# Attention of a fused attention and experts kernel: the values of the group two back issued ahead of the turn of the group one back

### What is the reference?

```python
def _attn_ref(q, k, v, n_sink, window):            # B=2, H=8, S=768, D=64, n_sink=4, window=128
    scores = scale * np.matmul(q, k.transpose(0, 1, 3, 2))
    is_sink = pos[None, :] < int(n_sink)
    rel = pos[:, None] - pos[None, :]
    keep = is_sink | ((rel >= 0) & (rel < int(window)))
    scores = np.where(keep, scores, -1000000000.0)
    scores = scores - np.max(scores, axis=-1, keepdims=True)
    a = np.exp(scores)
    a = a / (np.sum(a, axis=-1, keepdims=True) + 1e-09)
    return np.matmul(a, v)

def _moe_ref(x, w_gate, w1, w2):                   # x is 1536 x 512, 8 experts, 1024 hidden
    ...                                            # P: gates from x @ w_gate, balanced in 8 rounds
    for e in range(E):
        out += P[:, e:e + 1] * (np.maximum(x @ w1[e], 0.0) @ w2[e])

def _moe2_ref(x, w_in, w_out):                     # 2048 hidden
    r = np.maximum(x @ w_in, 0.0)
    return (r * r) @ w_out
```

### Which lines change?

In the loop over groups, ACT's four exponentials stand together; before, the third and fourth stood between and behind the two halves of the turn. TensorE's values of group c - 2 (with the sinks' values and "normalise" where a tile ends) stand ahead of the turn of group c - 1; before, they stood behind it. POOL's "pack" goes with the turn, so it stands behind "normalise" too. The waits, the buffers and the amount of work are the same.

```diff
             exps = [("exp", T, HG * g + j) for j in range(HG)]
-            order.append(tuple(exps[0:2]))
+            order.append(tuple(exps))
             if later:
                 order.append(later.pop(0))
-            if c >= 1:
-                one, two = turn_pieces(*groups[c - 1])
-                order += [one, (exps[2],), two, (exps[3],)]
-            else:
-                order.append(tuple(exps[2:]))
             if later and T + 1 == NT:
                 order.append(later.pop(0))
             order += [(load,) for load in others.get(c, [])]
             if c >= 2:
                 order += value_pieces(*groups[c - 2])
+            if c >= 1:
+                order += turn_pieces(*groups[c - 1])
             if later and T + 1 < NT:
                 order.append(later.pop(0))
```

### What does the profiler show before the change?

One profiled execution on the slowest core, in us unless ns is written; L12 is line 12 of the kernel. 1 busy time (PEld: TensorE's weight loads), 2 busy tenths in 40 slices (PEclk: granted clock), 3 DMA queues, 4 the chain that ended last, 5 costly groups with the idle time before them and its releaser, 6 DMA issues.

```text
span 1415.6 us, 19499 instructions
## 1 busy us (share of the span) xinstructions
PE 1382.1 (98%) x7303; PEld 1217.4 (86%) x7303; DVE 787.5 (56%) x1515; ACT 519.3 (37%) x1152; POOL 502.8 (36%) x499
## 2 busy tenths in 40 slices
PE   6888999999999999999999999999999999999998
PEld 5666789898889889888988888888888988888887
DVE  5776466545555555455545545554555576566565
ACT  5765533333233323333333333333333355423321
POOL 3553433563223332332233224323332263432310
PEclk9999999999999999999999999999999999999999
DMA  6421011101001110010011001100101010110102
GB/s 139 109 64 24 27 49 30 31 30 45 31 30 31 45 31 30 30 46 30 31 35 40 31 30 35 40 30 31 45 31 30 16 46 16 46 44 30 31 0 90
DMA packets 72595, 55.92 MB, mean 40 GB/s; under 512 B 40240, under 2 KB 60720, under 8 KB 72496
## 3 DMA queue, kind: packets, MB, share of 16 engines
q1 hardware_dynamic: 72496, 54.62, 13.0%
HBM read 51.46 MB, written 3.15 MB: 39 GB/s over the span
## 4 chain that ended last, share of the span: by engine, by line
PE 92%; DVE 3%; ACT 1%; issue 1%; POOL 1%; DMA 1%; SPq 0%; DVEq 0%; ACTq 0%; POOLq 0%
PE bank L826 46%; PE bank L805 40%; PE bank L675 1%; PE bank L701 1%; PE bank L734 1%; PE bank L710 1%; DMA k_raw<-in_k 1%; DVE prob L1288 0%; PE bank L743 0%; DVE x_sum L1179 0%; POOL acc L1455 0%; ACT prob L1032 0%; DVE part L1203 0%; ACT hid_hi L1015 0%; DVE r_row L1148 0%
## 5 line engine op out<-in xcount | busy, mean ns | idle before, releaser
L1235 DVE SCALAR_TENSOR_TENSOR acc<-bank,gate,acc 128x512 f32<-128x512 f32 x336 | 252.0, 751 | 376.4 <-PE bank L826 376.4
L826 PE MATMUL bank<-dn_hi,hid_lo 128*128 128x512 f32 x960 | 381.0, 397 | 0.0
L826 PE MATMUL bank<-dn_lo,hid_hi 128*128 128x512 f32 x960 | 379.1, 395 | 0.0
L805 PE MATMUL bank<-x_hi,up_hi 128*128 128x384 f32 x1120 | 376.8, 336 | 1.7 <-ACT part L992 1.2
L805 PE MATMUL bank<-x_lo,up_hi 128*128 128x384 f32 x1120 | 377.0, 337 | 0.0
L826 PE MATMUL bank<-dn_hi,hid_hi 128*128 128x512 f32 x960 | 373.6, 389 | 2.5 <-DVE hid_lo L1211 1.0
L805 PE MATMUL bank<-x_hi,up_lo 128*128 128x384 f32 x1120 | 374.5, 334 | 0.0
L1007 ACT ACTIVATE hid_hi<-part 128x384 fp32r<-128x384 f32 x192 | 100.9, 525 | 382.3 <-DVE part L1203 382.3
L805 PEld LDWEIGHTS bank<-x_hi,up_hi 128*128 128x128 f32 x1120 | 210.4, 188 | 25.0 <-ACT part L992 5.2
L805 PEld LDWEIGHTS bank<-x_lo,up_hi 128*128 128x128 f32 x1120 | 210.4, 188 | 20.9
L826 PEld LDWEIGHTS bank<-dn_hi,hid_lo 128*128 128x128 f32 x960 | 179.9, 187 | 38.2
(11 more groups left out here) (129 smaller groups left out, 1076.4 us busy)
## 6 DMA issues: line engine op xcount, KB each, us to landing
up_raw<-in_moe_w SPq DMA_DIRECT2D x32, 512.0 KB, 3.4
dn_raw<-in_moe_w SPq DMA_DIRECT2D x32, 512.0 KB, 3.6
up_raw<-in_moe_w_in SPq DMA_DIRECT2D x8, 512.0 KB, 3.6
dn_raw<-in_moe_w_out SPq DMA_DIRECT2D x8, 512.0 KB, 3.5
q_raw<-in_q SPq DMA_DIRECT2D x12, 256.0 KB, 4.0
k_raw<-in_k SPq DMA_DIRECT2D x12, 256.0 KB, 3.0
v_t<-in_v SPq DMA_DIRECT2D x12, 256.0 KB, 3.3
out<-acc SPq DMA_DIRECT2D x12, 256.0 KB, 2.0
```

Of the source, the lines that this page charges most:

```text
L805: i = raw.matmul(dst[:, 0:N], w[:, a, c, :], moving[:, m, c, :], start=(first and c == 0 and p == 0), stop=(c == 1 and p == 2), skip_group ...
L826: ins = raw.matmul(bank[D_BANKS[d % 2]][:, :], hid[:, 2 * j + half, cut], w[:, j, :], start=(j == 0 and p == 0), stop=(j == 1 and p == 2))
L1235: raw.scalar_tensor_tensor(acc[:, T, :], src, gate[:, T, x:x + 1], acc[:, T, :], ALU.mult, ALU.add).then_inc(dve_y, 1)
```

### How fast was the old version?

| | |
|---|---|
| time before, median of 3 runs | 1417.61 us (1416.41 to 1417.88) |
| the profiled execution's own time | 1417.36 us |
| span of its profile | 1415.6 us |
| PE (matmuls) busy | 1382.1 us, 98% |
| DVE busy | 787.5 us, 56% |
| ACT busy | 519.3 us, 37% |
| POOL busy | 502.8 us, 36% |
| chain that ended last, on PE | 92% |

### What happened to the run time?

The edit cost 1.0% of the run time.

The changed kernel takes 1432.17 us (1431.46 to 1433.37) against 1417.48 us for the kernel before: slower by 14.7 us, a ratio of 1.0101 with a 95% interval of 1.0088 to 1.0115. The profiled execution's span grew from 1415.6 to 1431.5 us.

A forecast was written before the change was run, and what follows sets the result against it. The prediction took TensorE's attention waits for the tile pairs, 12.6 us in all, as what can be gained; chains giving 0.5 and 1.0 us took 1.5 us off 1417.6, about 1416.1 us, between 1412.0 and 1419.4.

The forecast's parts named there:

- the gate's chain: Attention, from a tile's last values through normalise to the logits' copy: starts about 1.0 us earlier, 1.5 us off in all.
- ACT's copy had 1.0 us to spare: Steady attention stretch: copy after four exponentials ends about 102.3, values need it at 103.3, so no new wait.
- the forecast's sum: Attention chains up to 90 us: 0.5 us, 1.0 us and no more from the third; 1.5 us off 1417.6.
- its way to the other side: Attention: spare 1.0 us used up, or late pack delays DVE's scores; 0.4 us per group, 1421.6 us; slower 0.16.

### Why was the prediction wrong?

The main cause of the 14.7 us is POOL's pack, a copy of 0.24 us of the sinks' probabilities, for which DVE's masking of the next tile's scores and TensorE's turn of those probabilities wait. The change moved the turn behind the values, and the pack, which is planned with the turn, moved along: behind the weight splits and behind the tile's add in POOL's queue. With the pack alone put back ahead of both, the changed kernel took 1419.87 us against 1419.02 for the kernel before; with the pack alone moved back in the kernel before, that took 1434.54. Both directions were run, so this is shown.

- The forecast that values ahead of the turn would start normalise, and with it the gate's chain, one turn earlier (1.5 us off): the direction is borne out in part. The wait of the logits for POOL's add fell from 3.3 to 1.1 us, but that for the turned logits rose from 9.3 to 10.4. With the pack ahead and the values first the kernel took 1419.87 us; with the four exponentials together and the turn first, 1422.31: values first (with the weight splits ahead of the turn, which comes along) gives about 2.4 us. That is somewhat more than forecast, but not by the way forecast: the two waits together fell only from 12.6 us with the turn first to 11.9 with the values first, and where the rest came from is open. It was never the problem.
- The forecast that ACT's copy had 1.0 us to spare and makes no new wait: wrong in what it watched. The values indeed don't wait for the copy. But the scores that follow take a PSUM bank that the copy empties, and in the stretch that had no gap before they began at 112.88 us, 0.45 us late, right after a copy that ran from 112.16 for 0.58. Such waits sum to 3.4 us in the changed kernel. The four exponentials together, alone, cost 3.3 us (ratio 1.0023, 1.0013 to 1.0034). Together with the gain above this nearly cancels: the remaining 0.9 us of the run with the pack ahead is within its interval of nothing.
- The late pack: the forecast's sum put it at nothing, and only its way to the other side named it, behind the add, at 0.4 us in each of ten groups, 4 us in all. This is the step that failed: with the pack alone late, the kernel before lost 15.5 us. The pack's delay was read off the order of turn and values alone, and the line of the loop that places the loads and weight splits, which used to stand behind the turn and now stands ahead of it, was passed over. In six loop turns, from tile 2 to tile 5, that line holds a weight split on POOL, and such a split costs more than the 0.7 to 1.3 us that it runs: POOL stood 3.1 to 5.0 us ahead of each, waiting for ACT's half, which waits for this group's exponentials. A pack behind it depends on the scores of the next group, where before it had a whole loop turn in hand; the first late one ran at 39.06 us instead of 31.89. With the pack ahead of the add but still behind the splits the kernel took 1429.0 us, so the splits make up about 9 us, and the add some 3 to 5. That the add's part is near the 4 us named is luck: no run shows 0.4 us in each of ten groups.
- That POOL's queue can do this with an engine only 36% busy: a queue runs in order. The pack's input had long been there; what it waited for was the instruction ahead of it. The Trainium skill says in "Perfetto Trace Analysis", section "Tensor Engine Instruction (MATMUL, LD_WEIGHTS)", that ACT, DVE and GpSimd run strictly first in, first out; the trace agrees, with a pack at 43.66 us right behind a split that had stood 3.14 us.
- How the waits became 13.7 us: from the add of tile 0 to that of tile 4, 53.13 us after against 40.55 before, TensorE was idle for 10.25 us against 2.83 and busy for 42.88 against 37.72. So 7.4 of these 12.6 us are waits: the turn of the sinks' probabilities stood 6.6 us for the pack, and the turn of the row sums 1.6 us instead of 0.3, since DVE, which readies them, had stood 2.81 us for the same pack. The other 5.2 us are matmuls that ran longer: the mean granted clock of the stretch was 0.87, in slices of 3 us from 45 to 81 us between 0.50 and 1.00, where before it was 1.00. With the pack moved forward the same stretch took 42.01 us, 37.07 of them busy, at a granted clock of 1.00. That the clock came back with the pack is measured; that the waits brought it down is argued from the traces, since no run held the clock while keeping the waits.

### What carries over to other kernels?

A stage moved in a plan moves in every engine's queue that has a part in it: list the parts, also those of the least busy engine, and for each ask which instructions now stand ahead of it and what those wait for, not how long they run. Read such spare time in the stretch where side work (weight splits, loads) is in the queues, not in the smoothest one, and follow a late copy to all who wait for it: the reader of its result and the next writer of the buffer that it empties.

### What did the runs show of the hardware that was not expected?

Some of TensorE's waits were followed by a lower clock, so that they seem to have cost a second time. Between 39 and 45 us, where in the changed kernel TensorE stood for the row sums and for the pack, it was busy for 2.2 of 6 us; soon after it ran at half speed, 1.2 instead of 2.4 GHz: the granted clock from 45 to 48 us is 0.50, and the same sixteen value matmuls took, in the timeline after, first at the lower and then at the higher clock:

```profile
46.45 1.97 PE L731 MATMUL bank<-pT,v_t 128*64 128x128 f32 x16
...
51.88 1.09 PE L731 MATMUL bank<-pT,v_t 128*64 128x128 f32 x16
```

In two more places of that kernel the same followed: busy for 0.47 us from 54 to 57, then a granted clock of 0.78 and 0.66 in the next slices of 3 us; busy for 1.07 from 69 to 72, then 0.55 and 0.50. It did not always follow: with the pack between splits and values TensorE was busy for 0.65 us from 54 to 57, and the clock stayed at 1.00 up to 63.

The Trainium skill has two levels of this clock gate, and none between, in "TensorE: Matmul & The Clock Gate", section "Part 1: The HAM clock gate"; the trace agrees as far as these durations tell, 1.97 being 1.8 times 1.09; a slice with a clock in between is read here as one in which the level changed. At the lower clock the matmuls count as busy for longer: TensorE's busy time rose from 1382.1 to 1388.7 us in the slower kernel, so 6.6 of the 15.9 us by which the span grew count as busy and don't show among the waits.
